# Reordering the start of a Fourier transform and expert layer: single slots, a_in's store and load earlier, w_out's parts later

**Trace summary.** How to read it: one execution, slowest core, us unless ns; L and a number is a source line. 1 busy time by engine, 2 the same in 40 slices (tenths; PEclk the granted TensorE clock), 3 DMA queues, 4 the chain that set the end, 5 groups by cost and what they waited for, 6 DMA issues and landing times.

```text
span 861.3 us, 11133 instructions
## 1 busy us (share of the span) xinstructions
PE 850.0 (99%) x3848; PEld 701.3 (81%) x3848; DVE 436.8 (51%) x659; ACT 432.5 (50%) x477; POOL 540.5 (63%) x304
## 2 busy tenths in 40 slices
PE   8899999999999999999999999999999999999998
PEld 6478878788888888888888887878888888888886
DVE  5465545454555554445545544545545545455553
ACT  2465454555454454545455446445455455545543
POOL 1069978464657996755555997855556555566554
PEclk9999999999999999999999999999999999999999
DMA  8751030120014103021004202012001101000101
GB/s 302 230 163 55 25 101 3 47 75 25 1 60 150 49 6 99 1 59 62 25 1 161 74 25 87 17 35 86 25 0 52 35 1 46 1 1 9 41 0 49
DMA packets 31468, 49.14 MB, mean 57 GB/s; under 512 B 4813, under 2 KB 16221, under 8 KB 31421
## 3 DMA queue, kind: packets, MB, share of 16 engines
q1 hardware_dynamic: 31422, 48.47, 17.6%
HBM read 29.21 MB, written 19.25 MB: 56 GB/s over the span
## 4 chain that ended last, share of the span: by engine, by line
PE 94%; DMA 2%; DVE 1%; issue 1%; ACT 1%; SPq 0%; DVEq 0%; ACTq 0%
PE acc L504 20%; PE acc L510 20%; PE acc L506 20%; PE ring L473 10%; PE ring L474 10%; PE ring L475 10%; PE ring L468 2%; PE ring L428 2%; DMA xin<-x_dev 1%; DMA a_in<-a_scr 1%; PE acc L523 1%; PE ring L450 0%; DMA a_scr<-a_first 0%; SPq L250 0%; DVE wo_lo L729 0%
## 5 line engine op out<-in xcount | busy, mean ns | idle before, releaser
L383 POOL TENSOR_TENSOR g_lo<-g,g_hi 128x1024 fp32r<-128x1024 f32 (+1 forms) x192 | 454.0, 2365 | 298.7 <-ACT g_hi L646 298.6
L644 ACT ACTIVATE g<-h 128x1024 f32<-128x1024 f32 (+1 forms) x192 | 200.8, 1046 | 384.3 <-DVE h L749 384.1
L744 DVE SCALAR_TENSOR_TENSOR base<-u_mid,e_mid,ring 128x512 f32<-128x512 f32 (+1 forms) x192 | 141.4, 737 | 314.7 <-PE ring L475 314.6
L510 PE MATMUL acc<-g_lo,wo_hi 128*128 128x512 f32 (+1 forms) x768 | 297.2, 387 | 0.0
L504 PE MATMUL acc<-g_hi,wo_hi 128*128 128x512 f32 (+1 forms) x768 | 297.1, 387 | 0.0
L506 PE MATMUL acc<-g_hi,wo_lo 128*128 128x512 f32 (+1 forms) x768 | 297.0, 387 | 0.0
L646 ACT ACTIVATE g_hi<-h 128x1024 fp32r<-128x1024 f32 (+1 forms) x192 | 197.4, 1028 | 0.0
L510 PEld LDWEIGHTS acc<-g_lo,wo_hi 128*128 128x128 f32 x768 | 144.5, 188 | 28.2
L504 PEld LDWEIGHTS acc<-g_hi,wo_hi 128*128 128x128 f32 x768 | 144.6, 188 | 27.9
L506 PEld LDWEIGHTS acc<-g_hi,wo_lo 128*128 128x128 f32 x768 | 144.2, 188 | 27.9
L748 DVE TENSOR_TENSOR h<-base,ring 128x512 f32<-128x512 f32 (+1 forms) x192 | 130.2, 678 | 19.9 <-ACT g_hi L646 1.0
(11 more groups left out here) (57 smaller groups left out, 439.6 us busy)
## 6 DMA issues: line engine op xcount, KB each, us to landing
xin<-x_dev SPq DMA_DIRECT2D x28, 512.0 KB, 6.2
out_t<-out_sb SPq DMA_DIRECT2D x32, 256.0 KB, 3.5
a_in<-a_scr SPq DMA_DIRECT2D x48, 128.0 KB, 2.3
out_t<-out_sb SPq DMA_DIRECT2D x16, 241.0 KB, 3.9
a_scr<-a_out SPq DMA_DIRECT2D x6, 480.0 KB
a_scr<-a_out SPq DMA_DIRECT2D x6, 360.0 KB
win<-w_in SPq DMA_DIRECT2D x4, 512.0 KB, 5.6
wout<-w_out SPq DMA_DIRECT2D x2, 1024.0 KB, 8.0
```

The costliest lines, as they stand in the source:

```text
L383: nc.gpsimd.tensor_tensor(g_lo[r % LAG][:, :, 0:WIDTH[j]], g[:, r % 2, :, 0:WIDTH[j]], g_hi[r % LAG][:, :, 0:WIDTH[j]].bitcast(f32), ALU.s ...
L510: last = nc.tensor.matmul(acc[:, a, 0:WIDTH[j]], wo_hi[:, f, w], g_lo[r % LAG][:, s, 0:WIDTH[j]], start=False, stop=f == FB - 1)
L644: nc.scalar.activation(g[:, r % 2, :, 0:WIDTH[j]], h[:, r % 2, :, 0:WIDTH[j]], ACT.Silu)
L744: nc.vector.scalar_tensor_tensor(base[:, r % 2, w], u_mid[j][:, :], e_mid[:, f:f + 1], ring[:, half, 0, w], ALU.mult, ALU.add).then_inc(ba ...
```

**Timings so far.**

| what | value |
|---|---|
| time, median of 3 runs | 862.78 us (860.89 to 863.01) |
| time of the profiled execution | 863.2 us |
| its span | 861.3 us |
| granted TensorE clock, mean | 0.998 |
| TensorE busy | 850.0 us (99%) |
| VectorE, ScalarE, GpSimd busy | 436.8, 432.5, 540.5 us |
| chain that ended last | TensorE 94%, transfers 2%, VectorE 1%, ScalarE 1% |

**Reference program.**

```python
def _attn_ref(x):                       # x: 4 x 3008 x 256
    X = np.fft.fft(x, axis=1)
    X = np.fft.fft(X, axis=2)
    return X.real.astype(np.float32)

def _moe_ref(x, w_in, w_out):           # x: 12032 x 256, w_in: 256 x 2048, w_out: 2048 x 256
    h = x @ w_in
    g = h * (1.0 / (1.0 + np.exp(-h)))
    return (g @ w_out).astype(np.float32)
```

**Change tried.** The seven slots of the first batch are taken one by one (before, slots 4 and 5 went together), and TensorE folds the corners of the first five of them itself instead of four. w_in's last part is issued ahead of the store of slots 4 to 6, and the last two rows of the 47-point table ahead of x's slots 4 to 6. The first half of w_out and the store of a_first's remaining rows move behind the load of e_mid. ScalarE and VectorE take w_out's parts 0 and 1 later, with parts 2 and 3 behind them. w_out's rounded parts and rests lie in one tensor, whose second half shares its place with `a_first`, so that ScalarE waits for the last store of `a_first` before part 2; the wait of VectorE for it, ahead of the first unit, is gone.

```diff
-FIRST_GROUPS = [(0, 1), (1, 2), (2, 3), (3, 4), (4, 6), (6, 7)]
-FOLDED_BY_PE = 4
+FIRST_GROUPS = [(c, c + 1) for c in range(SLOTS)]
+FOLDED_BY_PE = 5
...
-GROUP_SLOT = [0, 1, 2, 3, 4, 6]
-AM_SLOT, UT_SLOT, UM_SLOT, UV_SLOT = 5, 7, 8, 9
-FIRST_SLOT = 11
+GROUP_SLOT = [0, 1, 2, 3, 4, 5, 7]
+AM_SLOT, UT_SLOT, UM_SLOT, UV_SLOT = 6, 8, 9, 10
+FIRST_SLOT = 12
...
-        wo_hi, wo_lo = sb("wo_hi", [P, FB, DIM], f32r), sb("wo_lo", [P, FB, DIM], f32r)
+        with ExitStack() as early:
+            sb("wo_first", [P, 2, FB // 2, DIM], stack=early)
+            a_first = sb("a_first", [ROWS, 2, SLOTS, DIM], stack=early)
+
+        wo = sb("wo", [P, 2, 2, FB // 2, DIM], f32r)
...
-            for c in range(1, SLOTS):
+            for c in range(1, PARTS[0][1]):
+                load_x(0, c)
+            sp.dma_start(dft47[:, 4:6, :], dft47_t[:, 4:6, :]).then_inc(dft47_end_loaded, 16)
+            for c in range(PARTS[0][1], SLOTS):
                 load_x(0, c)
...
-            sp.dma_start(dft47[:, 4:6, :], dft47_t[:, 4:6, :]).then_inc(dft47_end_loaded, 16)
...
             load_win(2)
+            load_win(3)
             store_a_first(slice(0, FIRST_ROWS), 4, SLOTS)
-            load_win(3)
-            load_wout(0)
             load_a(0, 0, stored=32)
             store_um()
-            store_a_first(slice(FIRST_ROWS, ROWS), 0, SLOTS)
             sp.wait_ge(um_stored, 16)
             load_mid(0, 0)
             store_w_mid()
             load_e_mid()
+            load_wout(0)
+            store_a_first(slice(FIRST_ROWS, ROWS), 0, SLOTS)
             load_wout(1)
...
@@ def round_wo(part):
                 act.wait_ge(wout_loaded[part * 2 // WO_PARTS], 16)
-                nc.scalar.activation(wo_hi[:, f, :], wout[:, f, :], ACT.Copy).then_inc(wo_hi_ready, 1)
+                if part >= WO_PARTS // 2:
+
+                    for kind in range(2):
+                        act.wait_ge(a_stored[kind], 48)
+                nc.scalar.activation(wo_part(part, 0), wout[:, f, :], ACT.Copy).then_inc(wo_hi_ready, 1)
...
@@ the scalar engine's list
             round_eo(3)
-            round_wo(0)
             round_eo(4)
             for parity in range(2):
                 half, _, _, fill = ring_slot(UV_SLOT + parity)
                 round_uv(0, parity, half, fill)
-            round_wo(1)
             round_eo(5)
             for r in range(LAG):
                 half, _, read, _ = ring_slot(FIRST_SLOT + r)
                 if r < 2:
                     round_eo(6 + r)
-                if r > 0:
-                    round_wo(1 + r)
                 silu(0, r, half, read)
+                for part in ([0], [1], [2, 3])[r]:
+                    round_wo(part)
...
@@ the vector engine's list
-            for t in range(4):
+            for t in range(5):
                 split_eo(t)
-            split_wo(0)
-            split_eo(4)
             for parity in range(2):
                 split_uv(0, 0, parity, (UV_SLOT + parity) % 2, 0)
-            split_wo(1)
             split_eo(5)
...
-            for kind in range(2):
-                dve.wait_ge(a_stored[kind], 48)
             dve.wait_ge(e_mid_loaded, 16)
             for r in range(LAG):
                 make_h(0, r, (FIRST_SLOT + r) % 2, FIRST_SLOT + r + 1)
                 if r < 2:
                     split_eo(6 + r)
-                if r > 0:
-                    split_wo(1 + r)
+                for part in ([], [0], [1, 2, 3])[r]:
+                    split_wo(part)
```

More of the change, by code:

```diff
@@ L149, in build @@
         out_sb = sb("out_sb", [P, 4, 512])
-        with ExitStack() as early:
-            a_first = sb("a_first", [ROWS, 2, SLOTS, DIM], stack=early)
         base = sb("base", [P, 2, 512])
@@ L204, in job_slot, with wo_part, wo_tile @@
             return ring_slot(FIRST_SLOT + LAG + jobs.index(job), b)
+        def wo_part(part, low):
+            n = FB // WO_PARTS
+            half, at = part * 2 // WO_PARTS, part % (WO_PARTS // 2) * n
+            return wo[:, half, low, at:at + n, :]
+        def wo_tile(f, low, w):
+            return wo[:, f * 2 // FB, low, f % (FB // 2), w]
         def place(r):
@@ L437, in dft47_first @@
                 n = (end - first) * P
+                at = slice(first % 4, first % 4 + end - first)
                 if GROUP_SLOT[i] >= 2:
@@ L445, in dft47_first @@
                         if i < FOLDED_BY_PE:
-                            nc.tensor.matmul(dst, table, xeo[:, first:end, s, 0], start=True, stop=False)
-                            last = nc.tensor.matmul(dst, dft47[0:ROWS, 2 + s] if kind else table, xeo[:, first:end, s, 1],
+                            nc.tensor.matmul(dst, table, xeo[:, at, s, 0], start=True, stop=False)
+                            last = nc.tensor.matmul(dst, dft47[0:ROWS, 2 + s] if kind else table, xeo[:, at, s, 1],
                                                     start=False, stop=True)
@@ L503, in layer2 @@
                         pe.wait_ge(g_hi_ready, n + 1 + SEED)
-                    nc.tensor.matmul(acc[:, a, 0:WIDTH[j]], wo_hi[:, f, w], g_hi[r % LAG][:, s, 0:WIDTH[j]],
+                    nc.tensor.matmul(acc[:, a, 0:WIDTH[j]], wo_tile(f, 0, w), g_hi[r % LAG][:, s, 0:WIDTH[j]],
                                      start=f == 0, stop=False)
-                    nc.tensor.matmul(acc[:, a, 0:WIDTH[j]], wo_lo[:, f, w], g_hi[r % LAG][:, s, 0:WIDTH[j]],
+                    nc.tensor.matmul(acc[:, a, 0:WIDTH[j]], wo_tile(f, 1, w), g_hi[r % LAG][:, s, 0:WIDTH[j]],
                                      start=False, stop=False)
@@ L509, in layer2 @@
                         pe.wait_ge(g_lo_ready, n + 1 + SEED)
-                    last = nc.tensor.matmul(acc[:, a, 0:WIDTH[j]], wo_hi[:, f, w],
+                    last = nc.tensor.matmul(acc[:, a, 0:WIDTH[j]], wo_tile(f, 0, w),
                                             g_lo[r % LAG][:, s, 0:WIDTH[j]], start=False, stop=f == FB - 1)
@@ L566, in _ @@
             pe.wait_ge(dft47_loaded, 16)
-            for i in range(FOLDED_BY_PE):
+            for i in range(PARTS[0][1]):
                 dft47_first(i)
@@ L570, in _ @@
             dft47_first(4)
+            dft47_first(5)
             dft47_mid(AM_SLOT)
-            dft47_first(5)
+            dft47_first(6)
             pe.wait_ge(fold_loaded, 16)
@@ L682, in _ @@
             nc.scalar.activation(ut[0:ROWS, 0:1], dft47[0:ROWS, 0, 0:1], ACT.Silu)
-            for i in range(5):
+            for i in range(6):
                 copy_a_first(i)
             copy_mid(am[:, :, :].rearrange("p b k -> p (b k)"), AM_SLOT)
-            copy_a_first(5)
+            copy_a_first(6)
             round_eo(0)
@@ L774, in split_wo @@
                 dve.wait_ge(wo_hi_ready, part + 1)
-                rest(wo_lo[:, f, :], wout[:, f, :], wo_hi[:, f, :]).then_inc(wo_lo_ready, 1)
+                rest(wo_part(part, 1), wout[:, f, :], wo_part(part, 0)).then_inc(wo_lo_ready, 1)
             for i, (first, end) in enumerate(FIRST_GROUPS):
```

**Predicted.** The prediction took the start, up to the loop's steady pace, as all the change can move: -4.7 us at unit 0 plus 4.9 us up to unit 3 gives +0.2 us, so 862.7 us, range 860.0 to 865.0 us.

**Outcome.** The kernel needs nearly the same time, 0.4% more.

The changed kernel takes 866.0 us (median of 12 runs, 862.83 to 866.97), the kernel before 862.53 us beside it: a ratio of 1.004, 95% interval 1.0029 to 1.0051. That is 3.5 us slower; 862.7 us and no change were forecast, with a range that ended at 865.0 us. The profiled execution took 864.07 us, 2 us less than the median, with a span of 862.1 us.

The account below looks back on a forecast made before the run.

Parts of the forecast that it names:

- no change: Whole kernel: the outcome held likeliest, at a chance of 0.68, against faster 0.18 and slower 0.14.
- nothing in the change touches that part: From about 62 us on: TensorE works almost without a gap, so only the moment of reaching the steady pace can move.
- The stretch from unit 0 to unit 3: Between both units' base rows: all four w_out parts now stand in it, 16.1 us instead of 11.2, an addition of 4.9 us.
- The standstill of TensorE ahead of the second tile: Just before unit 3 starts at about 52.1 us: TensorE stands still for some 4 us.
- The earlier start: Unit 0's base row at about 36.0 us instead of 40.72 us: a gain of 4.7 us.
- the end of w_in's transforms: Start of the kernel: weight transforms run through and end at about 29.4 us, some 4.3 us sooner.
- the arrival of e_mid: Ahead of unit 0: e_mid lands at about 35.5 us by its chain of three transfers.
- +0.2 us: Whole kernel: the net of -4.7 us at unit 0 and +4.9 us up to unit 3.

**Why the prediction was wrong.**

**The main cause of the slower time is code that comes late in the loop.** Twice, in the second and third pass of the loop, TensorE stands idle for 1.0 to 1.4 us ten matmuls behind the jump back, 2.4 to 2.5 us in all. The kernel before has no such idle stretch. The change puts about 35 more instructions on TensorE ahead of the loop (eight more matmuls on whole-precision data, at four instructions each in the profile's counts, and a few waits). With 12 tiny matmuls more ahead of the loop, the changed kernel took 863.5 us instead of 866.0 us, and the stretches were gone; with 8 tiny matmuls in the kernel before, and nothing of the change, the stretches appeared and that kernel took 863.7 us instead of 862.4 us; with single slots alone undone, which takes the added instructions away, they were gone too. So it is the place of the loop's code that decides.

What TensorE waits for is read from the traces. In all these kernels one packet of code, 16,384 bytes, is fetched right behind the jump. In each of the six stretches profiled, in three executions of two kernels, TensorE goes on 1.3 to 1.5 us after that packet has ended; the first time in the changed kernel the packet runs from 251.74 to 253.21 us, and TensorE goes on at 254.50 us. By this reading, what differs is only how many instructions TensorE has before it needs that packet: some two dozen in the changed kernel, by the ten matmuls and their weight loads that it gets through.

The Trainium skill, "Runtime: NRT & Kernel Launch", Instruction fetch mechanics, says that code comes in 16 KiB blocks of 256 instructions, fetched ahead in sequence, and that a taken branch to a block that isn't at hand forces a fetch and a stall. The packets of this trace agree in size. The stall here is not at the jump but behind the first ten matmuls after it, 2.4 us later (251.03 to 253.38 us), which the page does not tell.

**The step of the prediction that failed** is its first: "nothing in the change touches that part", said of everything behind 62 us. It is true of the program's work and its order, and not of where the loop's code lies. 2.5 us of the 3.5 us are there.

**The stretch from unit 0 to unit 3 was right.** From unit 0's base row (VectorE's first step on a unit) to unit 3's, 16.1 us were forecast with all four parts of w_out in between, and 16.0 us were measured (15.8 to 16.5 us in the executions with this order). The standstill of TensorE ahead of the second tile was forecast at some 4 us and is 3.3 us. That the four parts make it was shown by leaving out two: 10.6 us, no standstill, and 857.3 us instead of 863.5 us.

**The earlier start was under-sized.** 36.0 us were forecast for unit 0's base row, 40.72 us in the kernel before. It came at 33.2 and 36.0 us in two executions of the changed kernel, and at 34.1 us with the tiny matmuls, where x came as in the kernel before. The forecast put the end of w_in's transforms at 29.4 us and the arrival of e_mid at 35.5 us; in the first execution they came at 27.7 and 33.2 us. By itself this would have made the kernel some 2 us faster than forecast, an estimate from the 34.1 us.

**The term that was missing is the clock behind the standstill.** The prediction forecast the standstill and priced only the wait. After 3.3 us of idling the granted clock fell from 1.00 to 0.50 (1.2 GHz, the lower level): from 52.0 to 55.4 us in the changed kernel, from 53.0 to 59.8 us with the tiny matmuls. In the latter TensorE was busy for 6.2 of these 6.8 us, about 3 us of work lost by estimate. There the lead over the kernel before was 2.0 us at unit 3 and -0.2 us at unit 7; in the changed kernel itself it shrank from 2.7 to 2.1 us in the first execution, and in the second it went from -0.5 to -1.7 us. So behind unit 3 between 0.6 and 2.3 us were lost. The Trainium skill, "TensorE: Matmul & The Clock Gate", Part 1, says that an engine left idle falls back to half rate; the rows agree, at 0.50. The kernel before can pay this too, at another place: in its profile a wait of 2.4 us for a_in is followed by 3.68 us for 16 matmul records that take 1.95 us in the kernel after.

But the kernel before does not always pay it. Of its 50 executions timed beside these runs, 25 had a mean granted clock of 0.999 or more over the whole kernel and took 861.6 us at the median; the other 25, at 0.994 to 0.998, took 863.2 us. All 12 executions of the changed kernel and all 10 with the tiny matmuls were at 0.998 or less; with two of w_out's parts left out, 8 of 9 were at 1.000.

**The sum.** Without the stretches in the loop, the changed kernel is 1.1 us slower than before (ratio 1.0013, 1.0000 to 1.0026), where +0.2 us was forecast. That these two lie close is luck: a start some 2 us earlier than forecast and a clock that was not priced, up to 2.3 us, nearly cancel. With the stretches it is 3.5 us slower. What stays open: the runs do not show why the clock came back after 3.4 us in some executions and after 6.8 us in another, no run separates the clock from the standstill before it, so that its price is read from rows alone, and the order of w_out's parts was not undone cleanly, since with the parts earlier ScalarE waited for w_out's second half until 46.8 us and TensorE stood still for 4.6 us.

**What to carry to other kernels.**

A kernel with a loop of thousands of instructions has a term that no dependence shows: where a piece of code ends behind the loop's first instruction. When a change ahead of a loop adds or takes instructions, look in the later passes for idle time released by "issue" a few matmuls behind the jump, and test it with a few dozen instructions that do nothing. And when a change is forecast to make the matrix engine wait for 3 us, price the slower clock behind it as well, which here cost 0.6 to 2.3 us in one execution or another, and ask in how many executions the kernel before pays it already.

**What the runs showed of the hardware.**

- Idle stretches of 3.2 to 3.3 us ahead of the second tile were followed by 3.4 us (three executions) or 6.8 us (one) at a granted clock of 0.50. Idle stretches of 1.0 to 1.4 us in the loop were followed by no fall; a wait of 2.4 us was followed by one in the kernel before (at 33.7 us) and by none in the second execution of the changed kernel (at 10.2 us).
- Each of the two kernels fetched TensorE's code in 36 packets of 16 KB, some 27 us apart in most of the loop; the one behind the jump set TensorE idle for 0.8 to 1.4 us or not at all, by where the loop's code lay. TensorE went on 1.3 to 1.5 us after that packet's end.
- The arrival of x's second piece moved between 6.06 and 8.67 us from execution to execution, and the start of the kernel with it.
- VectorE's rest of one part of w_out took 1.22 us by itself; it took 2.13 us where GpSimd's work on g ran beside it for about its first half (49.86 to 50.91 us).
